# Another end of the spectral front and another order of the steps behind it, in a filter and two gated layers on one core

**Trace summary.** How to read it: one execution, slowest core, us unless ns; L and a number is a source line. 1 busy time by engine, 2 the same in 40 slices (tenths; PEclk the granted TensorE clock), 3 DMA queues, 4 the chain that set the end, 5 groups by cost and what they waited for, 6 DMA issues and landing times.

```text
span 1212.1 us, 22107 instructions
## 1 busy us (share of the span) xinstructions
PE 1176.9 (97%) x7792; PEld 1061.5 (88%) x7792; DVE 937.1 (77%) x1353; ACT 814.8 (67%) x1329; POOL 277.8 (23%) x284
## 2 busy tenths in 40 slices
PE   8986999999999999999999999999999999999997
PEld 5656999999999999999989889999999999999997
DVE  5788978878778787787877667778777778777776
ACT  3475665665656656666565567887788778778776
POOL 7676634433443334432211000000000000000000
PEclk9997999999999999999999999999999999999999
DMA  9862011203112021120000640111011000101100
GB/s 319 258 197 83 23 44 53 89 20 97 45 53 96 36 74 50 48 87 18 1 19 29 275 148 1 36 35 35 1 34 34 17 17 34 34 0 34 36 18 18
DMA packets 37748, 77.06 MB, mean 64 GB/s; under 512 B 3360, under 2 KB 24480, under 8 KB 37024
## 3 DMA queue, kind: packets, MB, share of 16 engines
q1 hardware_dynamic: 37664, 75.95, 18.9%
HBM read 45.79 MB, written 30.15 MB: 63 GB/s over the span
## 4 chain that ended last, share of the span: by engine, by line
PE 88%; DVE 4%; issue 3%; POOL 2%; ACT 1%; DMA 1%; SPq 0%; DVEq 0%; ACTq 0%; POOLq 0%
PE bank L516 21%; PE bank L518 21%; PE bank L517 21%; PE bank L714 6%; PE bank L713 6%; PE bank L712 6%; PE bank L498 2%; PE bank L465 1%; PE bank L486 1%; PE bank L476 1%; DVE h L1138 1%; DVE h_lo L1143 1%; POOL gv_lo L1346 1%; POOL spec L1339 1%; DMA f<-filt 1%
## 5 line engine op out<-in xcount | busy, mean ns | idle before, releaser
L516 PE MATMUL bank<-xn_hi,gv_hi 128*128 128x250 f32 (+1 forms) x1008 | 286.5, 284 | 3.8 <-DVE xn_lo L1104 2.6
L517 PE MATMUL bank<-xn_lo,gv_hi 128*128 128x250 f32 (+1 forms) x1008 | 283.3, 281 | 0.0
L518 PE MATMUL bank<-xn_hi,gv_lo 128*128 128x250 f32 (+1 forms) x1008 | 282.4, 280 | 0.0
L935 ACT CAST rt_hi<-right 128x750 fp32r<-128x750 f32 (+1 forms) x192 | 177.5, 930 | 82.5 <-DVE right L1203 53.2
L1211 DVE TENSOR_TENSOR rt_lo<-right,rt_hi 128x750 fp32r<-128x750 f32 (+1 forms) x192 | 204.6, 1072 | 25.9 <-ACT rt_hi L935 22.6
L516 PEld LDWEIGHTS bank<-xn_hi,gv_hi 128*128 128x128 f32 x1008 | 191.8, 190 | 12.9 <-issue 3.8
L517 PEld LDWEIGHTS bank<-xn_lo,gv_hi 128*128 128x128 f32 x1008 | 192.1, 191 | 8.0 <-issue 0.6
L518 PEld LDWEIGHTS bank<-xn_hi,gv_lo 128*128 128x128 f32 x1008 | 192.5, 191 | 0.0
L714 PE MATMUL bank<-rt_hi,out_both 128*128 128x250 f32 (+1 forms) x672 | 187.9, 280 | 0.0
L713 PE MATMUL bank<-rt_lo,out_both 128*128 128x250 f32 (+1 forms) x672 | 187.1, 278 | 0.0
L827 ACT CAST h_hi<-h 128x500 fp32r<-128x500 f32 (+1 forms) x144 | 88.4, 614 | 144.1 <-DVE h L1131 90.9
(11 more groups left out here) (109 smaller groups left out, 2178.1 us busy)
## 6 DMA issues: line engine op xcount, KB each, us to landing
out_both<-wrec SPq DMA_DIRECT2D x8, 896.0 KB, 8.4
x_ring<-x SPq DMA_DIRECT2D x16, 384.0 KB, 7.7
f<-filt SPq DMA_DIRECT2D x8, 768.0 KB, 10.0
by_j<-w_b SPq DMA_DIRECT2D x4, 1536.0 KB, 6.3
z_ring<-by_j SPq DMA_DIRECT2D x32, 192.0 KB, 4.1
mid<-staged SPq DMA_DIRECT2D x20, 250.0 KB, 2.4
yin<-mid SPq DMA_DIRECT2D x10, 500.0 KB, 3.7
out<-staged SPq DMA_DIRECT2D x20, 250.0 KB, 2.1
```

Source lines behind the costliest of these rows:

```text
L516: nc.tensor.matmul(acc, hi, xh, start=first, stop=False, skip_group_check=shared)
L517: nc.tensor.matmul(acc, hi, xl, start=False, stop=False, skip_group_check=shared)
L518: return nc.tensor.matmul(acc, lo, xh, start=False, stop=final, skip_group_check=shared)
L935: nc.scalar.copy(rt_hi[p % 2][:, a0:a1, 0:h], right[p % 2][:, a0 + 1:a1 + 1, 0:h]).then_inc((rh1_done, rh2_done)[part], 1)
```

**Old kernel.**

| what | value |
|---|---|
| median of 3 runs | 1220.29 us (1218.48 to 1221.23) |
| the profiled execution | 1213.9 us, span 1212.1 us |
| busy share of the span: PE, DVE, ACT, POOL | 97%, 77%, 67%, 23% |
| PE busy in 60 to 80, 80 to 100, 100 to 110, 110 to 120 us | 20.00, 11.78, 8.33, 7.52 us |
| granted TensorE clock in the same stretches | 1.00, 0.83, 0.82, 0.66 |
| PE busy in 300 to 560 us | 255.41 of 260 us, clock 1.00 |
| one VectorE reciprocal of 128x508 | 3.31 us |

**Task.**

```
X = rfft(x, axis=1)                       # x: 2 x 3008 x 256, fp32
y = irfft(X * (filt_r + 1j*filt_i), n=3008, axis=1).reshape(6016, 256)
rms = sqrt(mean(y*y, axis=-1) + 1e-6)
xn  = y / rms * rms_g
h   = silu(xn @ w_gate) * (xn @ w_val)    # 256 x 1536 each
x2  = h @ w_out                           # 1536 x 256
r   = relu(x2 @ w_in)                     # 256 x 2048
out = (s * r*r + b) @ w_out2              # 2048 x 256
```

**Patch.** For the first two tiles the squares are taken on ScalarE and not on GpSimd; the first tile's are summed by two fp32 matmuls without a split, one slice earlier. For the last two slices VectorE writes its two products unswapped, in two operations and not three, and step 3 takes them in two matmuls, the second with a table whose halves are swapped; GpSimd's addition falls away there. The products of slice 14 follow the inversion, the normalising follows them, and the products of slice 15 come last, as before. Step 4 of run (2, 1) is done before the first pair. Some mixing of weights goes from VectorE to GpSimd, and the low parts of the down weights are made one per step. In the steps the sixth product comes before the down projection. GpSimd's squares of later tiles are cut into operations of 250 columns.

```diff
+            def step3_direct(q, dp):
+                pe.wait_ge(swapped_in, 32)
+                pe.wait_ge(p_done, 6 * q + 3 * dp + 3)
+                pe.wait_ge(w_done, 2 * q + dp)
+                nc.tensor.matmul(bank[6][:, 0:COLS], tabs[:, TB3:TB4], direct(q)[:, dp, 0], start=True, stop=False)
+                nc.tensor.matmul(bank[6][:, 0:COLS], swapped[:], direct(q)[:, dp, 1], start=False, stop=True).then_inc(s3_mm, 1)
...
             def sums(t):
-                b = 7 if t == 0 else 6
-                pe.wait_ge(ssl_done, t + 1)
...
+                    nc.tensor.matmul(bank[b][:, cols], ones[:], sq[0][:, 0, cols], start=True, stop=False)
+                    nc.tensor.matmul(bank[b][:, cols], ones[:], sq[0][:, 1, cols], start=False, stop=True).then_inc(sum_mm, 1)
+                    return
...
                 if q == 13:
+                    sums(0)
+                if q == 14:
                     step4(2, 0)
...
-                if q == 14:
-                    sums(0)
                 step3(q - 1, 1)
             step2(ALL - 1)
-            step3(ALL - 2, 0)
-            step3(ALL - 2, 1)
+            step4(2, 1)
+            step3_direct(ALL - 2, 0)
+            step3_direct(ALL - 2, 1)
             open1(0)
-            step3(ALL - 1, 0)
             sixth(0)
-            step3(ALL - 1, 1)
             fifth(0)
-            pe.wait_ge(sqrt_done, 1)
-            step4(2, 1)
+            step3_direct(ALL - 1, 0)
+            step3_direct(ALL - 1, 1)
             open1(1)
+            sums(1)
             seventh(0)
             close1(0)
-            sums(1)
             sixth(1)
             fifth(1)
...
                 open1(g)
                 seventh(g - 1)
+                sixth(g)
                 down(g - 2, 0, 0)
                 down(g - 2, 0, 1)
...
                 down(g - 2, 1, 0)
-                sixth(g)
                 fifth(g)
...
+            def square_first(t, k):
+                a.wait_ge(y_done, (4, 6)[t])
+                if t:
+                    a.wait_ge(s1_mm, 2 * (ALL - 1))
+                nc.scalar.activation(sq_of(t)[:, k, 0:2 * half2(t)], y[:, k, ring(t)], ACT.Square).then_inc(sq_first, 1)
...
+            def products_direct(q, dp):
...
+                nc.vector.tensor_tensor(direct(q)[:, dp, 0], xs[:, 0:COLS], f[:, 0, cols], ALU.mult).then_inc(p_done, 1)
+                nc.vector.tensor_tensor(direct(q)[:, dp, 1], xs[:, 0:COLS], f[:, 1, cols], ALU.mult).then_inc(p_done, 2)
...
-            for q in range(ALL):
-                if q == ALL - 1:
-                    invert(0, 0, 1)
...
+            invert(0, 0, 1)
+            products_direct(ALL - 2, 0)
+            products_direct(ALL - 2, 1)
+            for k in range(HALVES):
+                normalise(0, k)
...
+            xn_low(3)
+            products_direct(ALL - 1, 0)
+            products_direct(ALL - 1, 1)
             sum11(0)
-            for j in range(4):
-                dn_low(j)
+            dn_low(0)
...
-            dn_low(4)
-            dn_low(5)
-            for n in range(4):
-                gv_mix(PAIRS1 - 1, n)
+            dn_low(1)
...
+                if g < PAIRS1:
+                    dn_low(g)
...
             def squares(t):
...
-                cols = y[:, :, ring(t)]
-                nc.gpsimd.tensor_tensor(sq[t % 2][:, :, 0:2 * half2(t)], cols, cols, ALU.mult).then_inc(sq_done, 1)
+                for i in range(2):
+                    for k in range(HALVES):
+                        part = y[:, k, first + i * w:first + (i + 1) * w]
+                        nc.gpsimd.tensor_tensor(sq[t % 2][:, k, i * w:(i + 1) * w], part, part, ALU.mult).then_inc(sq_done, 1)
```

More of the change, by code:

```diff
@@ L54 @@
 B11C, B21C, B22C, T1C, T2C, T3C, T4C = range(7)
+MIX1 = ((S1C, A22C, S3C, ALU.add), (S3C, A11C, S3C, ALU.subtract), (S2C, S1C, A11C, ALU.subtract), (S4C, A12C, S2C, ALU.subtract))
 FACTORS1 = {1: (A11C, B11C), 2: (A12C, B21C), 3: (S4C, B22C), 4: (A22C, T4C), 5: (S1C, T1C), 6: (S2C, T2C), 7: (S3C, T3C)}
@@ L159, in build @@
         rms = of_xn("rms", [P, 2 * MAX2], F32, 9 * HB)
+        sq1 = at("sq1", [P, HALVES, 2 * MAX2], F32, OFF_H + 8 * KB)
+        rms1 = at("rms1", [P, 2 * MAX2], F32, OFF_ST)
+        ss_hi1 = at("ss_hi1", [P, 2 * MAX2], F32R, OFF_ST + 2 * KB)
+        ss_lo1 = at("ss_lo1", [P, 2 * MAX2], F32R, OFF_ST + 4 * KB)
+        swapped = at("swapped", [P, P], F32, OFF_PR + 6 * KB)
         h = [at(f"h{i}", [P, 2, 2, MAX2], F32, OFF_H + 4 * HB * i) for i in range(3)]
@@ L196, in build @@
         warm_set, consts_in, pad_set = sem("warm_set"), sem("consts_in"), sem("pad_set")
-        tab1_in, tab2_in = sem("tab1_in"), sem("tab2_in")
+        tab1_in, tab2_in, swapped_in = sem("tab1_in"), sem("tab2_in"), sem("swapped_in")
         x_in = [sem(f"x_in{i}") for i in range(XRING)]
@@ L206, in build @@
         gv_in = [sem(f"gv_in{j}") for j in range(PAIRS1)]
-        gv_mixed, gv_hi_done, gv_lo_done = sem("gv_mixed"), sem("gv_hi_done"), sem("gv_lo_done")
+        gv_mixed, gv_mixed_late, gv_hi_done, gv_lo_done = (sem(n) for n in ("gv_mixed", "gv_mixed_late", "gv_hi_done", "gv_lo_done"))
         dn_in, dn_hi_done, dn_lo_done = sem("dn_in"), sem("dn_hi_done"), sem("dn_lo_done")
@@ L214, in build @@
         sq_done, ss_done, ssh_done, ssl_done = sem("sq_done"), sem("ss_done"), sem("ssh_done"), sem("ssl_done")
+        sq_first = sem("sq_first")
         sum_mm, sqrt_done, inv_done = sem("sum_mm"), sem("sqrt_done"), sem("inv_done")
@@ L277, in regions, with rms_of, ss_of, sq_of @@
             return bank[b][:].rearrange("p (u c) -> p u c", u=2)[:, :, 0:w]
+        def rms_of(t):
+            return rms1 if t == 1 else rms[t % 2]
+        def ss_of(t):
+            return (ss_hi1, ss_lo1) if t == 1 else (ss_hi[t % 2], ss_lo[t % 2])
+        def sq_of(t):
+            return sq1 if t == 1 else sq[t % 2]
+        def direct(q):
+            return {ALL - 2: spec, ALL - 1: prod}[q]
         def is0(t, n=0):
@@ L331, in _ @@
             load_x(8)
+            for dp in range(2):
+                sp.dma_start(swapped[dp * NR:(dp + 1) * NR], tab[(1 - dp) * NR:(2 - dp) * NR, TB3:TB4]).then_inc(swapped_in, 16)
             store_w(0, 0)
@@ L494, in step4 @@
                     pe.wait_ge(y_done, i)
-                if s == 3 and half == 0:
-                    pe.wait_ge(sqrt_done, 1)
+                if s in (2, 3) and half == 0:
+                    pe.wait_ge(sqrt_done, s - 1)
                 for k in range(GROUPS):
@@ L502, in sums @@
             def sums(t):
-                b = 7 if t == 0 else 6
-                pe.wait_ge(ssl_done, t + 1)
+                b = 7 if t <= 1 else 6
+                cols = slice(0, 2 * half2(t))
                 if t == 0:
-                    pe.wait_ge(y_done, 5)
-                elif t == 1:
+                    pe.wait_ge(ones_set, 1)
+                    pe.wait_ge(sq_first, 2)
+                    pe.wait_ge(y_done, 4)
+                    nc.tensor.matmul(bank[b][:, cols], ones[:], sq[0][:, 0, cols], start=True, stop=False)
+                    nc.tensor.matmul(bank[b][:, cols], ones[:], sq[0][:, 1, cols], start=False, stop=True).then_inc(sum_mm, 1)
+                    return
+                pe.wait_ge(ssl_done, 2 * t)
+                if t == 1:
+                    pe.wait_ge(y_done, 6)
+                elif t == 2:
                     pe.wait_ge(w_done, 2 * ALL)
@@ L510, in sums @@
                     pe.wait_ge(sqrt_done, t)
-                cols = slice(0, 2 * half2(t))
-                nc.tensor.matmul(bank[b][:, cols], ones_r[:], ss_hi[t % 2][:, cols], start=True, stop=False)
-                nc.tensor.matmul(bank[b][:, cols], ones_r[:], ss_lo[t % 2][:, cols], start=False, stop=True).then_inc(sum_mm, 1)
+                hi, lo = ss_of(t)
+                nc.tensor.matmul(bank[b][:, cols], ones_r[:], hi[:, cols], start=True, stop=False)
+                nc.tensor.matmul(bank[b][:, cols], ones_r[:], lo[:, cols], start=False, stop=True).then_inc(sum_mm, 1)
             def split_product(acc, hi, lo, xh, xl, first, final, shared=False):
@@ L755, in gv_high @@
             def gv_high(c):
-                a.wait_ge(gv_mixed, 4 * (c // 2 + 1))
+                if c < 8:
+                    a.wait_ge(gv_mixed, 4 * (c // 2 + 1))
+                else:
+                    a.wait_ge(gv_mixed_late, 4 * (c // 2 - 3))
                 if c < 5:
@@ L767, in dn_high @@
                 nc.scalar.copy(down_hi[:, cols], down_raw[:, cols]).then_inc(dn_hi_done, 1)
+            def square_first(t, k):
[3 more added lines that the diff above has]
+                nc.scalar.activation(sq_of(t)[:, k, 0:2 * half2(t)], y[:, k, ring(t)], ACT.Square).then_inc(sq_first, 1)
             def root(t):
                 a.wait_ge(sum_mm, t + 1)
+                if t == 1:
+                    a.wait_ge(p_done, 6 * (ALL - 2))
                 cols = slice(0, 2 * half2(t))
-                nc.scalar.activation(rms[t % 2][:, cols], bank[7 if t == 0 else 6][:, cols], ACT.Sqrt, bias=eps,
```

(140 more changed lines are left out.)

**After the run.** Change in run time: +0.4%.

The changed kernel takes 1223.29 us (median of 20 runs, 1220.59 to 1225.40), the kernel before 1218.14 us (20 runs, 1214.40 to 1221.30): the ratio is 1.004 with a 95% interval of 1.003 to 1.005. It is slower by about 5 us. The profiled execution took 1224.51 us with a span of 1222.7 us.

The account below looks back on a forecast made before the run. The prediction took TensorE, busy for 97% of the span, to bound the kernel. From 1220.3 us it took 9 us off for the front and 4 us for the repeated steps, giving 1207 us, range 1196 to 1220.

Parts of the forecast that it names:

- The front: Mainly at its end, TensorE's waits and lower clock would shrink, less the cost of added work: a gain of 9 us.
- 7 of waits: End of the front: most of TensorE's three waits (4.5, 2.6 and 1.6 us, 8.7 us in all) would go, say 7.
- 4 of clock: Around the front's waits, some 14 us at the lower clock: about half of the loss would come back, 4 us.
- 2 for the added matmuls: Front: four step-3 matmuls at about 0.88 us each and a dearer fp32 sum, 4 us, half of it in idle time.
- The steps: Repeated steps: an earlier sixth product and shorter GpSimd operations would cut TensorE's waits, a gain of 4 us.
- the wait for the low factor: Repeated steps: TensorE waits for the down projection's low factor, once in most tiles, 9.2 us in all; 4 us would go.
- The danger that was named: Steps: the early sixth product waits for ScalarE's copy, 0.25 us in each of 70 steps, 17 us, leaving about 1225 us.
- the 13% given to slower: Whole kernel: the chance of 0.13 that the change makes it slower, beside 0.8 for faster by over 0.2%.

**Why the prediction was wrong.**

**What decided.** The kernel became slower because the new order of the step took away what had hidden VectorE's emptying of a bank. The fifth product accumulates in the bank that the third product of the pair before has filled, and has to wait until VectorE has added it to h (0.68 us, begun when an equal operation ahead of it is done). In the old order a quarter of the down projection and the sixth product lay between, on TensorE about 0.7 us each; in the new one the quarter alone. TensorE then stands still in every plain step: a pair took 8.03 us instead of 7.60. Putting the sixth product back, with all else of the change kept, gave 1197.3 us against 1223.3; the new place alone in the old kernel gave 1238.8 us against 1217.6; and the early sixth product with the fifth moved behind one more quarter gave 1202.5 us, with no stall. In the traces the steps from pair 1 to pair 66 took 537.3 us before, 540.6 with all of the change but the new order and GpSimd's short operations, 531.8 with the short operations too, and 554.1 with the new order on top. The order of the step costs 21 to 25 us and is the main cause.

**The front: right, and in part by luck.** The prediction took 9 us off the end of the front: 7 of waits and 4 of clock, less 2 for the added matmuls. The traces gave 9.1 us, from 93.3 to 84.2 us between the same two marks. TensorE's idle time there fell by 8.0 us, from 12.4 to 4.4; the waits that had been named went, and new ones took some of the gain: 1.6 us for ScalarE's copy of the first pair and 1.3 us for the copies between the direct products. Its busy time fell by 1.1 us only, since the added matmuls took back most of what the clock gave. The clock came back wholly and not by half: 1.00 from 80 to 120 us, where it had been 0.66 to 0.83. But the 4 us that were called half of its loss were near the whole. The prediction's own figures (14 us, matmuls of 0.42 us in place of 0.28) give a loss of 4.7 us; in the trace TensorE worked for 11.9 us at the lower level, where the matmuls of 254 columns start 0.21 us apart and not 0.12, which makes about 5 us, an estimate. A loss taken too high and a share taken too low offset each other. With the sixth product in its old place and GpSimd's operations long, which leaves the front, the moved work and the earlier split for the second layer, the kernel took 1206.6 us against 1217.6, so 11 us less.

**The steps: the step that failed.** For the repeated steps the prediction said: "The sixth product ahead of it gives VectorE 0.7 us more, and shorter GpSimd operations hold VectorE up less; I take 4 us." Both halves are true of the wait for the low factor, and each was seen. The new order alone, in the kernel before, cut it from 9.2 to 3.1 us. GpSimd's short operations, in the old order, removed it and were worth 9.3 us (1206.6 us with long ones, 1197.3 with short ones), more than twice the 4 us for both. But the sentence looks only at what the sixth product moves ahead of. It doesn't ask what it moves away from, and there it had covered VectorE's reading of the fifth product's bank. A gain of 4 us was forecast for a part that cost 17 us net between pair 1 and pair 66.

**The danger that was named: right in size, wrong in place.** For a slower kernel the prediction named the early sixth product as the danger, with 0.25 us in each of 70 steps, 17 us in all, by a wait for ScalarE's copy behind the pair's opening. From pair 1 to pair 66 the steps did grow by 16.9 us, 0.26 us on average, already net of the low factor's waits. The wait for that copy came twice in the whole trace, 2.0 us, and the kernel with the fifth product moved behind one more quarter, where the sixth is just as early, took 536.4 us for the same steps. So it is luck that the 1225 us named for this case lie near the measured 1223.3: the 13% given to slower rested on the wrong neighbour.

**What stays open.** With the sixth product back and the operations long, the steps from pair 1 to pair 66 still took 540.6 us where the kernel before took 537.3. Pair by pair, 1.3 of these 3.3 us lie in the first tile, in whose steps the moved work stands, about 0.1 us in each of the eight later changes of tile, and 1.2 us around a stretch of 3.4 us at the lower clock (605.4 to 608.8 us) that no other trace has there. Which piece of the moved work makes the first tile longer was not separated.

**What to carry to other kernels.**

A product that moves in an in-order queue has two neighbourhoods: look at what it will now overtake, and at what it was covering where it stood. For each accumulator bank, count the matmul time between the last write of one use and the first write of the next, and compare it with the time that the reader needs, its own queue included (here, both counted from the start of the third product's last matmul: the fifth could have come after 0.80 us, and the read ended after 1.06). And when a change couples several parts, the sum can hide a good one: here two parts worth about 11 and 9 us were buried under one that cost 21 to 25.

**What the runs showed of the hardware.**

A wait costs TensorE more than the idle time that the profile prints for it: 0.16 us were printed and 0.43 us lost per pair. The weight load behind the wait starts only when the wait ends (its own idle time was 0.58 us), and the first matmul behind it is followed after 0.22 us in place of 0.11 to 0.12. The page of the Trainium skill "TensorE: Matmul & The Clock Gate", section "Architectural detail: the array is 16× 32×32, not 1× 128×128", says that TensorE can pull weight loads ahead of matmuls in flight; in this trace it didn't do so across the semaphore wait.

The granted clock stayed at 1.00 between 100 and 110 us in the changed kernel, where TensorE was busy for 7.88 of these 10 us. In the kernel before it fell to the lower level at 93.3 us, when a wait of 2.6 us lay behind and the 4.5 us wait for GpSimd's sum was just beginning; it rose at 103.6, and was low again from 110.4 to 117.2 us, from within the 1.6 us wait for the second tile's square sum.

An operation of VectorE that takes 0.68 us alone took 1.79 us beside one GpSimd operation of 1.86 us, and 1.08 us beside GpSimd's same work cut into four.
